# Second MLP: the second projection of four of six pairs, in two of three token blocks, as seven block products

### What is the reference?

```python
# linear attention, then two MLPs, float32 throughout; 2304 tokens, d_model 512
num = phi(q) @ (phi(k).T @ v); den = phi(q) @ sum(phi(k)) + 1e-6
x = num / den                                   # per head, then heads side by side
x = relu(x @ w_in) ** 2 @ w_out                 # d_ff 2048
out = (sigmoid(x @ w_gate) * (x @ w_val)) @ w_out2   # d_ff 1536
```

### Which lines change?

In the second and third block of the second MLP (`seven(q)` is true for pairs 0 to 3 of these) the second projection is done by seven block products too: 384 tokens by 128 channels by 256 columns each. For that, Pool forms four sums of tiles of `hid` and splits seven operands (`g_ops`, one buffer) instead of four tiles; Scalar rounds seven tiles of 384. The differences of the weights' blocks are formed and split by Pool and Scalar in the second block of the first MLP and kept in DRAM. Vector sums each product up in a region of `x` of its own, and after pair 3 Pool puts the seven together with seven additions of 768. Pairs 4 and 5 stay plain and add to the result. PSUM is laid out anew: banks A and B are single instead of double, in both MLPs, and the results of the plain second projection have five banks instead of three; a seven-product result takes two banks of six, with bank D as the sixth.

```diff
+    Q7 = Q2 + PAIRS[1]
+    SEVEN = (1, 4, 5, 6, 7, 2, 3)
...
-        ab0_ps = ctx.enter_context(nc.psum_tensor("ab0_ps", [P, 2, 512], F32))
-        b1_ps = ctx.enter_context(nc.psum_tensor("b1_ps", [P, 512], F32))
-        y_ps = ctx.enter_context(nc.psum_tensor("y_ps", [P, 3, 512], F32))
-        d_ps = ctx.enter_context(nc.psum_tensor("d_ps", [P, 512], F32))
-        a1_ps = ctx.enter_context(nc.psum_tensor("a1_ps", [P, 512], F32))
-        bank_a = (ab0_ps[:, 0, 0:HALF], a1_ps[:, 0:HALF])
-        bank_b = (ab0_ps[:, 1, 0:HALF], b1_ps[:, 0:HALF])
-        bank_d = (d_ps[:, 0:HALF], d_ps[:, 0:HALF])
+        y_ps = ctx.enter_context(nc.psum_tensor("y_ps", [P, YB + 1, 512], F32))
+        b_ps = ctx.enter_context(nc.psum_tensor("b_ps", [P, 512], F32))
+        a_ps = ctx.enter_context(nc.psum_tensor("a_ps", [P, 512], F32))
+        bank_a, bank_b, bank_d = a_ps[:, 0:HALF], b_ps[:, 0:HALF], y_ps[:, YB, 0:HALF]
...
+        def acc(blk, i):
+
+            t = blk % NB
+            return x[:, i - 2, t * TB:(t + 1) * TB] if 2 <= i <= 5 else x[:, {1: 0, 6: 1, 7: 2}[i], 0:TB]
...
+        def seven(q):
+
+            return q >= Q7 and (q - Q2) % PAIRS[1] < PAIRS_7
...
+        def op_source(q, i):
+
+            u = units_of(q)[-1]
+            h, s = hid[:, u % 3], hid[:, (u - 1) % 3]
+            return (h[:, 0, :], h[:, 1, :], s[:, 1, :], s[:, 2, :], s[:, 0, :], h[:, 3, :], s[:, 3, :])[i]
...
+            def weight_differences(k):
+
+                b11, b12, b21, b22 = (d_raw[:, c, h * 256:(h + 1) * 256] for c in range(2) for h in range(2))
+                pool.wait_ge(d_landed, 16 * (PAIRS[0] + k + 1))
+                if k == 0:
+                    pool.wait_ge(up_lo, 2 * PAIRS[0])
+                else:
+                    pool.wait_ge(t_lo, k)
+                nc.gpsimd.tensor_tensor(s_raw[:, 0, :], b12, b11, ALU.subtract).then_inc(t_set, 1)
+                nc.gpsimd.tensor_tensor(s_raw[:, 2, :], b22, b12, ALU.subtract).then_inc(t_set, 1)
+                pool.wait_ge(t_set, 4 * k + 1)
+                nc.gpsimd.tensor_tensor(s_raw[:, 1, :], b22, s_raw[:, 0, :], ALU.subtract).then_inc(t_set, 1)
+                pool.wait_ge(t_set, 4 * k + 3)
+                nc.gpsimd.tensor_tensor(s_raw[:, 3, :], s_raw[:, 1, :], b21, ALU.subtract).then_inc(t_set, 1)
+
+            def differences_rest(k):
+                pool.wait_ge(t_hi, k + 1)
+                for at in (slice(0, 2), slice(2, 4)):
+                    r = nc.gpsimd.tensor_tensor(a_raw[:, 1, at, :].bitcast(F32R), s_raw[:, at, :], a_raw[:, 0, at, :],
+                                                ALU.subtract)
+                r.then_inc(t_lo, 1)
...
+            def tile_sum(q, i):
+
+                u, k = units_of(q)[-1], q - Q2
+                h, s = hid[:, u % 3], hid[:, (u - 1) % 3]
+                pool.wait_ge(gated_set, 2 * k + (2 if i == 3 else 1))
+                if i in (1, 2):
+                    pool.wait_ge(a_used, k + 1)
+                if i in (1, 3):
+                    pool.wait_ge(tile_sums_set, 4 * sevens(q) + i)
+                to, in0, in1, op = ((s[:, 1, :], h[:, 2, :], h[:, 1, :], ALU.add),
+                                    (s[:, 2, :], s[:, 1, :], h[:, 0, :], ALU.subtract),
+                                    (s[:, 0, :], h[:, 0, :], h[:, 2, :], ALU.subtract),
+                                    (s[:, 3, :], h[:, 3, :], s[:, 2, :], ALU.subtract))[i]
+                nc.gpsimd.tensor_tensor(to, in0, in1, op).then_inc(tile_sums_set, 1)
+
+            def op_rest(q, i):
+                pool.wait_ge(op_hi, OPS * sevens(q) + i + 1)
+                nc.gpsimd.tensor_tensor(g_ops[:, i, 1, :], op_source(q, i), g_ops[:, i, 0, :].bitcast(F32),
+                                        ALU.subtract).then_inc(op_lo, 1)
+
+            def put_together(blk):
+
+                c0 = OPS * (blk - NB - 1)
+                pool.wait_ge(y_summed, y_before(Q2 + (blk - NB) * PAIRS[1] + PAIRS_7))
+                steps = ((6, 6, 1, ALU.add, None), (7, 6, 7, ALU.add, 1), (6, 6, 5, ALU.add, 2), (4, 7, 4, ALU.subtract, 2),
+                         (5, 5, 7, ALU.add, 3), (2, 2, 1, ALU.add, None), (3, 3, 6, ALU.add, 3))
+                for to, in0, in1, op, after in steps:
+                    if after is not None:
+                        pool.wait_ge(c_set, c0 + after)
+                    nc.gpsimd.tensor_tensor(acc(blk, to), acc(blk, in0), acc(blk, in1), op).then_inc(c_set, 1)
...
-                    if n == units_of(q)[-1]:
+                    if n == units_of(q)[-1] and seven(q):
+                        for i in range(3):
+                            tile_sum(q, i)
+                        for i in range(5):
+                            op_rest(q, i)
+                        tile_sum(q, 3)
+                        for i in range(5, OPS):
+                            op_rest(q, i)
+                    elif n == units_of(q)[-1]:
                         for j in range(4):
                             g_rest(q, j)
+                    if blk == 1 and 1 <= p <= PAIRS[1]:
+                        differences_rest(p - 1)
+                    if blk == 1 and p < PAIRS[1]:
+                        weight_differences(p)
...
+                    if seven(n) and not seven(n + 1):
+                        put_together(blk)
...
+                if seven(q):
+                    sp.dma_start(dn_sums_of(q).rearrange("p a s n -> p (a s n)").bitcast(F32), sum_kept[(q - Q2) % PAIRS[1]]
+                                 ).then_inc(dn_landed[q % 2], 16)
...
-                    if i == 0 and u >= 2:
-                        if u - 2 >= U2 and (u - U2) % 2 == 1:
-                            pe.wait_ge(a_used, (u - 2 - U2) // 2 + 1)
+                    if i == 0 and u >= 1:
+                        if u - 1 >= U2 and (u - 1 - U2) % 2 == 1:
+                            pe.wait_ge(a_used, (u - 1 - U2) // 2 + 1)
                         else:
-                            pe.wait_ge(a_copied, u - 1 if u - 2 < U2 else U2 + (u - 2 - U2) // 2 + 1)
-                    if i == 1 and u >= 2:
-                        pe.wait_ge(sum_set, 5 * (u - 2) + 5)
+                            pe.wait_ge(a_copied, u if u - 1 < U2 else U2 + (u - 1 - U2) // 2 + 1)
+                    if i == 1 and u >= 1:
+                        pe.wait_ge(sum_set, 5 * (u - 1) + 5)
+                    if i == 2 and u == 0:
+                        pe.wait_ge(num_copied, HEADS * UNITS)
                     if i == 2 and u >= 1:
                         pe.wait_ge(sum_set, 5 * u - 1)
-                    if i == 1 and u == 1:
-                        pe.wait_ge(num_copied, HEADS * UNITS - 1)
+                    if i == 2 and u == units_of(q)[0] and p >= 2 and seven(q - 2):
+                        pe.wait_ge(y_summed, y_before(q - 2) + 6)
...
-                            mm = nc.tensor.matmul(bank[u % 2], up_w[u % 3][:, wp, a, k * P:(k + 1) * P],
+                            mm = nc.tensor.matmul(bank, up_w[u % 3][:, wp, a, k * P:(k + 1) * P],
...
+            def down_seven(q):
+                pe.wait_ge(dn_landed[q % 2], 16 * dn_loads(q))
+                pe.wait_ge(y_summed, y_before(q))
+                blocks, sums = dn_raw_of(q), dn_sums_of(q)
+                for i, product in enumerate(SEVEN):
+                    pe.wait_ge(op_lo, OPS * sevens(q) + i + 1)
+                    if i >= 3:
+                        pe.wait_ge(y_summed, y_before(q) + i - 2)
+                    if i == 2:
+                        pe.wait_ge(sum_set, 5 * units_of(q + 1)[-1] + 4)
+                    for j in range(3):
+                        at = i % 3 * 1024 + j * 256
+                        for m, (gp, wp) in enumerate(TERMS):
+                            w = {1: blocks[:, wp, 0, 0:256], 2: blocks[:, wp, 1, 0:256], 3: blocks[:, wp, 1, 256:512],
+                                 4: sums[:, wp, 3, :], 5: sums[:, wp, 0, :], 6: sums[:, wp, 1, :],
+                                 7: sums[:, wp, 2, :]}[product]
+                            mm = nc.tensor.matmul(y_wide[:, at:at + 256], g_ops[:, i, gp, j * P:(j + 1) * P], w,
+                                                  start=m == 0, stop=m == 2)
+                    mm.then_inc(y_done, 1)
...
-                    if o >= 3:
-                        pe.wait_ge(y_summed, o - 2)
+                        pe.wait_ge(g_lo, 4 * plains(q) + 4)
+                    if q >= 1 and seven(q - 1) and n == 0:
+                        pe.wait_ge(y_summed, o)
+                    elif o >= YB:
...
+            def op_top(q, i):
+                k = q - Q2
+                if seven(q - 1):
+                    act.wait_ge(y_done, y_before(q - 1) + i + 1)
+                else:
+                    act.wait_ge(y_done, y_before(q))
+                if i == 0:
+                    act.wait_ge(a_used, k + 1)
+                elif i in (1, 5):
+                    act.wait_ge(gated_set, 2 * k + (1 if i == 1 else 2))
+                else:
```

(142 more changed lines are left out.)

33 lines of the change are left out of this document (19 added, 14 removed).

### Where does the old version spend its time?

How to read it: one execution, slowest core, us unless ns; L and a number is a source line. 1 busy time by engine, 2 the same in 40 slices (tenths; PEclk the granted TensorE clock), 3 DMA queues, 4 the chain that set the end, 5 groups by cost and what they waited for, 6 DMA issues and landing times.

```text
span 998.7 us, 15625 instructions
## 1 busy us (share of the span) xinstructions
PE 985.0 (99%) x5728; PEld 940.3 (94%) x5728; DVE 584.5 (59%) x937; ACT 414.7 (42%) x674; POOL 544.9 (55%) x557
## 2 busy tenths in 40 slices
PE   7999999999999999999999999999999999999998
PEld 6899999989999999999999999999899999999997
DVE  5688777965454454544545456555655555555555
ACT  4877777875445333252333633333321113021110
POOL 4833333599998731645317998999921342531111
PEclk9999999999999999999999999999999999999999
DMA  7222223316769755554542735875985556665531
GB/s 203 77 75 73 80 78 116 124 62 235 262 248 358 290 190 175 205 192 167 190 174 101 270 137 230 301 276 235 356 305 206 200 222 220 222 239 215 191 116 63
DMA packets 45216, 191.77 MB, mean 192 GB/s; under 512 B 22240, under 2 KB 24288, under 8 KB 32096
## 3 DMA queue, kind: packets, MB, share of 16 engines
q1 hardware_dynamic: 45008, 190.72, 53.6%
q10 hardware_dynamic: 144, 0.20, 0.1%
HBM read 134.81 MB, written 56.10 MB: 191 GB/s over the span
## 4 chain that ended last, share of the span: by engine, by line
PE 93%; DVE 2%; POOL 1%; ACT 1%; issue 1%; SPq 1%; DMA 0%; DVEq 0%; ACTq 0%
PE y_ps L727 20%; PE ab_ps L704 16%; PE y_ps L731 15%; PE d_ps L704 12%; PE b_ps L704 9%; PE a_ps L704 6%; PE num_ps L627 5%; PE proj_ps L578 4%; PE kv_ps L597 4%; PE q_tr_ps L609 1%; POOL x_ops L368 1%; DVE den L1014 1%; PE kv_ps L591 1%; DMA a_raw<-w_in 0%; SPq L451 0%
## 5 line engine op out<-in xcount | busy, mean ns | idle before, releaser
L345 POOL TENSOR_TENSOR g_split<-hid,g_split 128x384 fp32r<-128x384 f32 x168 | 166.5, 1018 | 315.3 <-ACT g_split L943 315.3
L1114 DVE TENSOR_TENSOR x<-y_ps,x 128x384 f32<-128x384 f32 (+1 forms) x258 | 155.2, 603 | 127.1 <-PE y_ps L727 81.1
L727 PE MATMUL y_ps<-g_split,dn_w 128*128 128x384 f32 x1152 | 203.3, 334 | 0.4 <-DVE x L1111 0.4
L727 PEld LDWEIGHTS y_ps<-g_split,dn_w 128*128 128x128 f32 x1152 | 200.0, 188 | 0.7 <-DVE x L1111 0.7
L704 PE MATMUL ab_ps<-x_ops,up_w 128*128 128x384 f32 x900 | 171.2, 335 | 0.0
L704 PEld LDWEIGHTS ab_ps<-x_ops,up_w 128*128 128x128 f32 x900 | 157.9, 188 | 1.2
L731 PE MATMUL y_ps<-dn_w,g_split 128*128 128x512 f32 x648 | 150.1, 390 | 0.0
L731 PEld LDWEIGHTS y_ps<-dn_w,g_split 128*128 128x128 f32 x648 | 121.3, 188 | 25.0 <-issue 0.3
L704 PE MATMUL d_ps<-x_ops,up_w 128*128 128x384 f32 x720 | 144.1, 334 | 0.0
L704 PEld LDWEIGHTS d_ps<-x_ops,up_w 128*128 128x128 f32 x720 | 126.5, 188 | 0.0
L704 PE MATMUL b_ps<-x_ops,up_w 128*128 128x384 f32 x540 | 108.1, 334 | 0.0
(11 more groups left out here) (68 smaller groups left out, 1212.6 us busy)
## 6 DMA issues: line engine op xcount, KB each, us to landing
up_w<-up_kept SPq DMA_DIRECT2D x40, 1792.0 KB, 7.4
up_kept<-up_w SPq DMA_DIRECT2D x20, 1792.0 KB, 9.2
dn_w<-dn_kept SPq DMA_DIRECT2D x28, 1024.0 KB, 4.8
dn_kept<-dn_w SPq DMA_DIRECT2D x14, 1024.0 KB, 6.7
d_raw<-w_out SPq DMA_DIRECT2D x14, 512.0 KB, 4.6
q_in<-q_t SPq DMA_DIRECT2D x8, 576.0 KB, 4.0
out<-x SPq DMA_DIRECT2D x18, 256.0 KB, 6.2
v_one<-v_n SPq DMA_DIRECT2D x32, 128.0 KB, 3.5
```

The costliest lines, as they stand in the source:

```text
L345: nc.gpsimd.tensor_tensor(g_split[:, q % 2, 1, at, :], hid[:, u % 3, at, :], g_split[:, q % 2, 0, at, :].bitcast(F32), ALU.subtract).then_ ...
L727: mm = nc.tensor.matmul(y_ps[:, o % 3, 0:HALF], dn_w[:, q % 2, wp, c, r % KC * P:(r % KC + 1) * P], g, start=c == 0 and m == 0, stop=c == ...
L1114: nc.vector.tensor_tensor(to, of, to, ALU.add).then_inc(y_summed, 1)
```

### What were the times without the change?

| | us |
|---|---|
| median of 3 runs | 999.18 (998.78 to 999.53) |
| profiled execution, its own time | 1000.49 |
| its span | 998.7 |
| TensorE busy | 985.0 (99%) |
| Vector busy | 584.5 (59%) |
| Scalar busy | 414.7 (42%) |
| Pool busy | 544.9 (55%) |
| the chain that ended last, on TensorE | 93% |

### What was predicted before the run?

The prediction took TensorE to bound the second MLP; -4.7 from the products, +4 from Pool's chain, +2 for bank A and +1 for B gave about +2.3 us: 1001.4 us, range 997.0 to 1005.0.

### What happened to the run time?

The edit cost 1.0% of the run time.

The kernel with the change takes 1008.22 us (median of six runs, 1007.03 to 1013.85); the kernel before took 999.29 us beside it. The ratio is 1.0103, with a 95% interval of 1.0078 to 1.0127. The forecast of 1001.4 us had the direction right and the size wrong: 9 us were lost, not 2, and the time lies above the range.

What follows compares the result with a forecast made beforehand.

Steps and rivals of the forecast that it cites:

- The gain: Second projection of the second MLP: 63 matmuls of 256 take 7.5 to 7.6 us; eight pairs save 4.5 to 5 us.
- the price of Pool's chain behind pair 0: Pairs 0 and 1 of two blocks: Pool's eleven operations, about 11 us, delay Vector's copy; 2 us each, 4 us.
- the forecast's wait: Pair 1's second unit, fourth product: Vector's copy waits until all seven operands are split; 2 us in each of two blocks.
- Single banks: One bank each: A costs 2 us where weights are still prepared, B 1 us where pairs follow directly.
- The strongest way to the other side: Pool's chain ends earlier, Scalar's lateness vanishes after one stall, only 2 us of waits stay: 996.5 us; no chance given.
- Scalar's lateness: Where weights are still prepared, Scalar reads A late; TensorE waits about 1 us in up to four pairs, 2 us.
- The rival that the loss is spread: Rival in the experiment with pair 0 plain: three quarters of the loss stay, over 1003 us; no chance given.

### Why the direction was right and the size wrong

The change had been forecast to cost 2.3 us: 4.7 gained by the products, 4 lost where Pool's long chain holds up the start of two blocks, 3 lost to single banks. It cost 9. **The main cause of the measured outcome is the start of the second and of the third block of the second MLP, where pair 1 follows pair 0 with no projection between. TensorE lost 3.39 us there twice, waiting for bank A, and its granted clock then fell from 1.00 to 0.50, which took 2.68 and 1.64 us more. With 0.4 us twice for bank B, these two places lost 11.9 us.** With pair 0 done plainly, and so without the long chain behind it, the same stretches went from 35.63 and 34.60 us to 29.53 and 29.57, and the kernel from 1008.2 to 1001.4 us, though six of the eight projections by seven products ran as before. (That kernel does pair 0's work and leaves its result out of the output.)

- **The gain.** Forecast: 4.5 to 5 us, at a pitch of 0.12 us for a matmul of 256 columns. Measured: 7.70 us for 63 of them (0.122 each) against 8.20 us for 36 of 512 columns, so 0.5 us for a pair and 4.0 for eight. Nearly right. The Trainium skill (TensorE: Matmul & The Clock Gate, Back-to-back issue gap) gives N / 2.4 + 2.5 ns for the gap of isolated matmuls, 109 ns at 256 columns and 216 at 512. This trace, a stream with a weight load for each matmul, has 122 and 228, so some 15 ns over N / 2.4 where the page has 2.5; the narrow ones, of which there are more, pay it more often.
- **The step that failed: the price of Pool's chain behind pair 0, put at 2 us for each block, 4 in all. The runs showed 6.8 us of waiting there, and 4.3 us of half clock behind it.** The forecast found the place and the length of the chain (Pool was to be done 11.9 us after the pair's last product; it was done after 11.8). But it took the wrong wait for the last one. It looked at Vector's copy into the slot of `hid`, needed at the fourth product of the next pair's second unit. The wait that stopped TensorE came earlier, at that unit's first product. Bank A is single now; the sigmoid that empties it stands in Scalar's queue behind the rounding of pair 0's seventh operand; and this waits for a tile sum that Pool does only after five splits. With the sigmoid alone moved ahead of that rounding the kernel took 1004.6 us: the wait at the first product was gone, and the forecast's wait was there, 1.76 us in the third block where 2 had been forecast. It is real, and it is second in line. In the second block the unit's weights landed 0.89 us late in that run, which the longer stall would have hidden.
- **The term that was missing: the clock.** The forecast priced a wait at its length and had the clock nowhere. With 18 unused matmuls in each of the two stalls, and nothing else changed, the granted clock stayed at 1.00 behind them and the kernel took 1004.9 us, 3.3 less (another 0.8 us went where one of the two fillers had to wait for its weights). A stall of 3.39 us so costs 5 to 6. The Trainium skill (TensorE: Matmul & The Clock Gate, What's actually happening) says that the array's clock is gated to 1.2 GHz when idle, and that activity releases it to 2.4; the two levels seen here, 0.50 and 1.00, agree, and both falls came around an idle time.
- **Single banks.** Forecast: 2 us for A in the first block, as a wait of 1 us in up to four pairs, and 1 us for B. Measured: one wait for A, in one pair, 1.11 us, and 0.47, 0.39 and 0.4 us at the three block starts for B. With every pair plain and the new banks kept, the kernel took 1002.7 us, 3 more than before. Of that 2.7 us are these waits (1.45 us for A there), and 0.7 come back at the first projection of the first MLP. What makes up the last us is not settled.
- **The strongest way to the other side** had been 996.5 us, if Pool's chain ends earlier than laid out and Scalar's lateness vanishes after one stall. Half of it held: in the first block Scalar was late once. The chain was as long as laid out, and it made Scalar late where it had not been looked for.
- **The rival that the loss is spread** over all pairs with seven products, by a busier Pool, a busier Vector or more loads, is out as the main cause: with three of four such pairs kept in each block 6.8 of the 9 us were back, although two of the eight savings of 0.5 us were given up.
- **Left open.** Single runs of the change lie between 1007.03 and 1013.85 us. A source of such a spread was seen in the profiled runs of two experiments, with pair 0 plain and with a projection put between the pairs: one gate on Vector took 6.97 us, and TensorE lost some 4 us behind it. The profiled run of the change does not have it: there the same gate took 0.97 us, and two operations of Pool beside it took 3.02 us instead of 1.99. Whether its longer runs have it was not shown. Putting a projection between pairs 0 and 1 brought 1014.3 us: it cut the wait for the sigmoid to 0.33 us, but it left too little time to split the operands of the new block, and the first pair's units took 5.0 and 5.3 us longer.

### What carries over to other kernels?

Where an engine's in-order queue gets a new wait, look at what stands behind it in that queue, and whether the bottleneck engine needs that: with one bank in place of two, a late reader becomes a stop. Price a longer chain where the least work lies between its start and its use, here the seam between two blocks, and not in the steady state, where a projection hid it. And where the bottleneck is TensorE, add to a forecast stall the clock behind it: here 1.6 to 2.7 us for a stall of 3.4, and 1.7 for one of 1.8.

### What was not expected of the hardware?

The granted clock fell to 0.50 around stalls of 3.4 us, behind one of 1.76 us, and, in the kernel with a projection between pairs 0 and 1, behind 1.94 and then 0.59 us of idle time; it stayed at 1.00 behind 0.89 and 0.59 us a few us apart and behind the wait of 0.87 us in the first block. In one of the two stalls of 3.4 us it had fallen before TensorE resumed, in the other only after.

Vector's gate multiplies 768 elements from two operands in SBUF. In the kernel before it took 0.96 us where Pool was idle and up to 2.46 us where Pool was busy, but it took 6.97 us in two experiments, where Pool did its operations on SBUF with no gap between them, from 682.70 us on in the kernel with pair 0 plain. The Trainium skill (SBUF — State Buffer, Who interferes with whom) says that a Vector instruction with two SBUF inputs contends with a Pool instruction that reads SBUF. The two traces agree; and there Vector got its turn only after some seven of Pool's instructions, of 0.7 to 1.0 us each, had gone by. With the same code up to that point the turn can fall the other way: in the profiled runs of the change and of the kernel with the filled stalls this gate took 0.97 us, and Pool's first two operations took 3.02 us instead of 1.99 and 2.02. What decides it was not found.
